# A rebuilt attention stage that takes expert 0 into its periods

**Profile.** How to read it: one execution, slowest core, us unless ns; L and a number is a source line. 1 busy time by engine, 2 the same in 40 slices (tenths; PEclk the granted TensorE clock), 3 DMA queues, 4 the chain that set the end, 5 groups by cost and what they waited for, 6 DMA issues and landing times.

```text
span 2386.3 us, 38280 instructions
## 1 busy us (share of the span) xinstructions
PE 2292.4 (96%) x14262; PEld 1943.2 (81%) x14262; DVE 775.0 (32%) x1352; ACT 558.1 (23%) x1037; POOL 514.7 (22%) x407
## 2 busy tenths in 40 slices
PE   7998989889999999999999999999999999999996
PEld 5797988777888888888888888888888888788885
DVE  5787877452222222222222222222222221311111
ACT  3443443411121121121112112112111211322221
POOL 3222212111031131022113113113112210522321
PEclk9988989999999999999999999999999999999998
DMA  9655533301020020001001002001000100100000
GB/s 177 93 82 82 82 55 81 94 3 48 5 62 9 9 62 5 8 27 43 9 7 59 9 9 62 9 9 43 22 9 14 56 9 4 53 14 13 13 19 21
DMA packets 235518, 88.89 MB, mean 37 GB/s; under 512 B 180144, under 2 KB 228272, under 8 KB 235440
## 3 DMA queue, kind: packets, MB, share of 16 engines
q1 hardware_dynamic: 235440, 87.79, 16.7%
HBM read 76.66 MB, written 11.11 MB: 37 GB/s over the span
## 4 chain that ended last, share of the span: by engine, by line
PE 77%; DVE 1%; issue 1%; DMA 0%; SPq 0%; POOL 0%; ACT 0%; DVEq 0%; ACTq 0%; POOLq 0%
PE mbank L1093 32%; PE mbank L1107 32%; PE mbank L1264 8%; PE mbank L1279 4%; DVE sums L1031 0%; DVE x_lo L1226 0%; DMA early<-p_rows 0%; POOL early L951 0%; DMA stage<-v3o 0%; DMA p_rows<-by_token 0%; DVE early L1015 0%; DVE h_lo L1006 0%; SPq L905 0%; SPq L909 0%; DVE x_hi L1229 0%
## 5 line engine op out<-in xcount | busy, mean ns | idle before, releaser
L1006 DVE SCALAR_TENSOR_TENSOR h_lo<-mbank,h_hi 128x512 fp32r<-128x512 f32 x384 | 265.4, 691 | 963.8 <-ACT h_hi L980 963.7
L980 ACT ACTIVATE h_hi<-mbank 128x512 fp32r<-128x512 f32 x384 | 229.5, 598 | 1266.0 <-PE mbank L1093 1266.0
L1093 PE MATMUL mbank<-x_hi,w_hi 128*128 x1152 | 450.7, 391 | 12.0 <-DVE h_lo L1006 10.6
L1093 PE MATMUL mbank<-x_lo,w_hi 128*128 x1152 | 450.3, 391 | 0.0
L1093 PE MATMUL mbank<-x_hi,w_lo 128*128 x1152 | 450.3, 391 | 0.0
L1107 PE MATMUL mbank<-h_hi,w_lo 128*128 128x512 f32 x1152 | 448.6, 389 | 0.0
L1107 PE MATMUL mbank<-h_hi,w_hi 128*128 128x512 f32 x1152 | 448.6, 389 | 0.0
L1107 PE MATMUL mbank<-h_lo,w_hi 128*128 128x512 f32 x1152 | 448.3, 389 | 0.0
L951 POOL TENSOR_TENSOR early<-early 128x512 f32 (+1 forms) x144 | 182.5, 1298 | 1119.9 <-DVE early L1015 1093.7
L1093 PEld LDWEIGHTS mbank<-x_hi,w_hi 128*128 128x128 f32 x1152 | 217.4, 189 | 58.4 <-issue 13.4
L1093 PEld LDWEIGHTS mbank<-x_lo,w_hi 128*128 128x128 f32 x1152 | 217.6, 189 | 45.4
(11 more groups left out here) (158 smaller groups left out, 2178.5 us busy)
## 6 DMA issues: line engine op xcount, KB each, us to landing
stage<-in_moe_w_dram SPq DMA_DIRECT2D x128, 192.0 KB, 2.6
early<-p_rows SPq DMA_DIRECT2D x48, 256.0 KB, 3.3
k_pad<-in_k_dram SPq DMA_DIRECT2D x12, 384.0 KB, 6.5
k_raw<-in_k_dram SPq DMA_DIRECT2D x24, 192.0 KB, 5.0
q_pad<-in_q_dram SPq DMA_DIRECT2D x12, 384.0 KB, 7.1
v_raw<-in_v_dram SPq DMA_DIRECT2D x24, 192.0 KB, 4.6
x_rows<-y SPq DMA_DIRECT2D x96, 48.0 KB, 2.1
early<-x_rows SPq DMA_DIRECT2D x6, 768.0 KB, 6.2
```

The lines of the kernel that those rows point to most:

```text
L980: act.activation(h_hi[:, f % RING], banks[f % 2][:], ACT.Relu).then_inc(high_h, 1)
L1006: dve.scalar_tensor_tensor(h_lo[:, f % RING], banks[f % 2][:], 0.0, h_hi[:, f % RING].bitcast(F32), ALU.max, ALU.subtract).then_inc(low_h, 1)
L1093: mm = pe.matmul(banks[f % 2][:], w[:, f, rows], x[:, k, tile], start=first, stop=(k == K - 1 and x is xl))
```

**Old kernel.**

| what | value |
|---|---|
| median time | 2384.89 us |
| profiled execution: its own time, its span | 2387.98 us, 2386.3 us |
| PE busy over the span | 2292.4 us (96%) |
| DVE, ACT, POOL busy over the span | 775.0, 558.1, 514.7 us |
| 200 to 300 us, attention: PE, DVE, ACT busy; granted clock | 93.06, 78.78, 50.12 us; 0.91 |
| 460 to 520 us, around the first expert tile: PE busy; clock | 51.61 us; 0.91 |
| 600 to 2000 us, expert tiles: PE, DVE busy; clock | 1400.0, 317.7 us; 1.00 |

**Task.**

```python
# attention: B=4, H=8, S=768, D=48
for t in range(S):
    y[:, :, t] = q_t @ state
    state += b_t * outer(k_t, v_t - k_t @ state)      # k_t of length one
# mixture of experts: x (3072, 384), 8 experts, inner width 1024
P = exp(x @ w_gate - max); 8 rounds: P /= rows; P /= columns; P *= N / E
for e in range(8):
    out += P[:, e:e+1] * (relu(x @ w1[e]) @ w2[e])
# bilinear layer
result = (((out @ v1) * (out @ v2)) @ v3) @ v_out
```

**Modification.** The attention is rewritten in 64-row form. Keys and queries are turned in pairs of heads (`KT`, `QT`); the gram (`GR`) and gate (`GA`) products are 64x64, two heads side by side; the composition of the inverse (`C1`, `C2`) works on 32x32 blocks. Each recurrence stage handles 8 pairs at once in one of three PSUM banks that all small work shares in a fixed order. The outputs (`Y`) are made already turned (48 rows by 64 steps) and copied by DMA inside SBUF into `x_sb`; ScalarE and GpSimd split them into `x01`, so the stage after the attention goes away. The period's logits (`LG`) are made in the period. The weights of expert 0 are loaded and split in the prologue. In period g, tile g-1 goes through expert 0: the recurrence of both chunks comes first, and all makes and uses follow it, between the preparation of the periods to come. Results of these tiles and their split inputs go to DRAM and return later. Tile 5 follows the last period; expert 0's shares are applied afterwards by GpSimd (18 products of 128x512). Experts 1 to 7 and the bilinear layer keep their form.

```diff
+STEPS = (("make", 0), ("make", 1), ("make", 2), ("use", 0), ("make", 3), ("use", 1), ("make", 4), ("use", 2),
+         ("make", 5), ("use", 3), ("make", 6), ("use", 4), ("make", 7), ("use", 5), ("use", 6), ("use", 7))
...
     @block.tensor
+        def by_pair(out, width, i, *terms):
+            for p in range(8):
+                for n, (lhs, rhs, depth, rows_out) in enumerate(terms):
+                    for h in range(2):
+                        rows = slice(h * HALF, h * HALF + depth)
+                        mm = pe.matmul(out[h * HALF:h * HALF + rows_out, p * width:(p + 1) * width], lhs(rows, p), rhs(rows, p),
+                                       start=(n == 0), stop=(n == len(terms) - 1))
...
+        def body(g):
+            for c in range(GROUP):
+                residuals(g, c)
+                writes(g, c)
+                outputs(g, c)
+                updates(g, c)
+            steps(g, range(6))
+            if g + 1 < GROUPS:
+                turn("QT", g + 1)
+                steps(g, (6,))
+                products("GA", g + 1, q_turned)
+                steps(g, (7, 8))
+                compose("C1", g + 1)
+                steps(g, (9,))
+                compose("C2", g + 1)
+                steps(g, (10,))
+                if g + 2 < GROUPS:
+                    turn("KT", g + 2)
+                    steps(g, (11,))
+                    products("GR", g + 2, k_turned[:, g % 2])
+                    steps(g, (12, 13))
...
+                logits(g)
+                steps(g, (14, 15))
...
     @block.vector
+            def between(j):
+                if j == 0:
+                    subtract(g, 0)
+                if j == 2:
+                    subtract(g, 1)
+                if j == 9:
+                    update(g, 0)
+                if j == 10:
+                    update(g, 1)
+                if j == 11:
+                    subtract(g, 2)
+                if j == 13:
+                    subtract(g, 3)
+                if j == 19:
+                    update(g, 2)
+                if j == 20:
+                    update(g, 3)
+                if j == 22:
+                    low(0)
+                if j == 25:
+                    low(1)
+                if j == 28:
+                    low(2)
+            if g + 1 < GROUPS:
+                invert(g + 1, between)
+                low(3)
+                give(g + 1)
+                low(4)
...
+                    norms(g + 2, range(4))
+                low(5)
...
+                    norms(g + 2, range(4, NORM))
+                low(6)
...
+                    take(g + 2)
+                low(7)
```

More of the change, by code:

```diff
@@ L42, with bank_order, fill, place @@
 LAG = 2
-def attention(nc, q, k, v, beta, x_rows, v3, v_out, v3o, w1, w2, early):
+NORM = 12
+INV = 2 * (BLK - 1) + 2
+LOADS = 32
+X_PARTS = 10
+X_LOADS = 16 * X_PARTS
+STEPS = (("make", 0), ("make", 1), ("make", 2), ("use", 0), ("make", 3), ("use", 1), ("make", 4), ("use", 2),
+         ("make", 5), ("use", 3), ("make", 6), ("use", 4), ("make", 7), ("use", 5), ("use", 6), ("use", 7))
+def bank_order():
+    order = []
+    def fill(kind, g, numbers):
+        order.extend((kind, g, i) for i in numbers)
+    for kind, n in (("KT", 4), ("GR", 4), ("QT", 4), ("GA", 4), ("C1", 2), ("C2", 2)):
+        fill(kind, 0, range(n))
+    fill("KT", 1, range(4))
+    fill("GR", 1, range(4))
+    for g in range(GROUPS):
+        for c in range(GROUP):
+            for kind in ("R", "T", "Y", "U"):
+                fill(kind, g, (2 * c, 2 * c + 1))
+        if g + 1 < GROUPS:
+            for kind, n in (("QT", 4), ("GA", 4), ("C1", 2), ("C2", 2)):
+                fill(kind, g + 1, range(n))
+        if g + 2 < GROUPS:
+            fill("KT", g + 2, range(4))
+            fill("GR", g + 2, range(4))
+        fill("LG", g, (0,))
+    return order
+def place(g):
+    return (g + 2) % TILES
+ORDER = bank_order()
+AT = {op: n for n, op in enumerate(ORDER)}
+BY_DVE = ("R", "U")
+def made_by(kind, g, i):
+    return AT[kind, g, i] + 1
+def act_by(kind, g, i):
+    return sum(op[0] not in BY_DVE for op in ORDER[:AT[kind, g, i] + 1])
+def dve_by(kind, g, i):
+    return sum(op[0] in BY_DVE for op in ORDER[:AT[kind, g, i] + 1])
+def attention(nc, ctx, q, k, v, beta, w_gate, w1, w2, v3, v_out, v3o_rows, x_kept, y_kept):
     def by_slot(a):
@@ new lines, in attention @@
+    by_expert = sb("by_expert", [128, E, TS])
+    by_token_sb = sb("by_token", [128, E * TS])
+    with ExitStack() as first:
+        v_out_sb = sb("v_out_sb", [128, FC, DM], scope=first)
+        v3_sb = sb("v3_sb", [128, 2, FC * 128], scope=first)
+        v3_turned = sb("v3_turned", [128, 2, FC * 128], scope=first)
+        v3o_sb = sb("v3o_sb", [128, 2, DM], scope=first)
+    h_hi = sb("h_hi", [128, RING, T], F32R)
+    h_lo = sb("h_lo", [128, RING, T], F32R)
+    x01 = sb("x01", [128, 2, 2, K, T], F32R)
@@ new lines, in attention, with tmp @@
+    with ExitStack() as early:
+        def tmp(name, shape, dt=F32):
+            return sb(name, shape, dt, early)
+        k_turned = tmp("k_turned", [128, 2, SLOTS, CHUNK])
+        q_turned = tmp("q_turned", [128, SLOTS, CHUNK])
+        gates = tmp("gates", [128, SLOTS, CHUNK])
+        t_turned = tmp("t_turned", [128, SLOTS, CHUNK])
+        gram = tmp("gram", [128, SLOTS, BLK])
+        d_turned = tmp("d_turned", [128, SLOTS, BLK])
+        tokens = tmp("tokens", [128, B * H, HALF])
+        l_prob = tmp("l_prob", [128, BLK, BLK])
+        k_raw = tmp("k_raw", [128, 2, SLOTS, D])
+        v_raw = tmp("v_raw", [128, SLOTS, D])
+        cross = tmp("cross", [128, SLOTS, BLK])
+        d_prob = tmp("d_prob", [128, BLK, BLK])
+        prod = tmp("prod", [128, BLK * BLK // 4])
+        delta = tmp("delta", [128, PAIRS, D])
+        state = tmp("state", [128, PAIRS, D])
+        y_turned = tmp("y_turned", [128, PAIRS, CHUNK])
+        x_sb = tmp("x_sb", [128, K, T])
+        square = tmp("square", [128, PAIRS, D])
+        ident = tmp("ident", [128, 128])
+        earlier = tmp("earlier", [128, 128])
+        mask = tmp("mask", [128, CHUNK])
+        norm = tmp("norm", [128, 7, SLOTS])
+        length = tmp("length", [128, 2, SLOTS])
+        b_hat = tmp("b_hat", [128, SLOTS])
+        b_raw = tmp("b_raw", [128, 2, SLOTS])
+        b_prob = tmp("b_prob", [128, BLK])
+        gate = tmp("gate", [128, K, E])
+        apart = tmp("apart", [128, 264])
+        ye = tmp("ye", [128, K, T])
@@ new lines, in attention @@
+    d_natural = gram
+    x_rest = sb("x_rest", [128, TILES - 2, 2, K, T], F32R)
+    stage1 = sb("stage1", [128, RING, K * 128])
+    stage2 = sb("stage2", [128, RING, DM])
+    acc = sb("acc", [128, K, N])
+    scaled = sb("scaled", [128, K, T])
+    p_wide = sb("p_wide", [128, 2, T])
+    p_first = sb("p_first", [128, 2, T])
+    banks = [ctx.enter_context(nc.psum_tensor(f"bank{i}", [128, 512], F32)) for i in range(8)]
+    w_stage = [x_sb[:].rearrange("q k t -> q (k t)").rearrange("q (s n) -> q s n", s=RING),
+               ye[:].rearrange("q k t -> q (k t)").rearrange("q (s n) -> q s n", s=RING)]
@@ new lines, in attention, with w_piece @@
+    v3o_stored = [sem(f"v3o_stored{i}") for i in range(2)]
+    w_loaded = [sem(f"w_loaded{i}") for i in range(2 * RING)]
+    w_high, w_low = sem("w_high"), sem("w_low")
+    g1_done, g2_done, high_h, low_h = sem("g1_done"), sem("g2_done"), sem("high_h"), sem("low_h")
+    low1, low2, scaled_ready = sem("low1"), sem("low2"), sem("scaled_ready")
+    block = ctx.enter_context(nc.Block())
+    def w_piece(i):
+        f = i // 2
+        return w_stage[i // RING % 2][:, i % RING], ((w2_hi, w2_lo) if i % 2 else (w1_hi, w1_lo)), f
@@ new lines, in _, with values, ones, give_turned @@
+    @block.gpsimd
+    def _(pool):
+        def values(g):
+            pool.wait_ge(v_loaded, 64 * g + 64)
+            pool.wait_ge(norm_step, NORM * g + NORM)
+            pool.tensor_tensor(v_raw[:], v_raw[:], length[:, g % 2].unsqueeze(2).to_broadcast([128, SLOTS, D]),
+                               ALU.mult).then_inc(v_ready, 1)
+        def ones(g):
+            if g:
+                pool.wait_ge(inv_ready, 2 * g)
+            pool.memset(d_prob[:], 0.0).then_inc(ones_zero, 1)
+            pool.wait_ge(ones_zero, g + 1)
+            pool.memset(d_prob[:].rearrange("q i j -> q (i j)")[:, 0:BLK * BLK:BLK + 1], 1.0).then_inc(ones_ready, 1)
+        def give_turned(g):
+            pool.wait_ge(inv_ready, 2 * g + 1)
+            if g:
+                pool.wait_ge(made, made_by("T", g - 1, 3))
+            else:
+                pool.wait_ge(turned_zero, 1)
+            for a in range(4):
+                rows, cols = slice(a * BLK, (a + 1) * BLK), slice(a % 2 * BLK, (a % 2 + 1) * BLK)
+                pool.tensor_copy(t_turned[rows, :, cols], d_turned[rows]).then_inc(t_copied, 1)
+                pool.wait_ge(t_copied, 4 * g + a + 1)
+        def masks(g):
+            for c in range(GROUP):
+                slots = slice(c * PAIRS, (c + 1) * PAIRS)
```

(161 more changed lines are left out.)

1393 lines of the change are left out of this document (623 added, 770 removed).

**After the run.** The kernel now needs 0.63% more time.

| | before | after |
|---|---|---|
| median time | 2386.29 us (6 runs) | 2400.68 us (6 runs) |
| ratio, 95% interval | | 1.0063 (1.0047 to 1.0078) |
| span of the profiled execution | 2386.3 us | 2398.3 us |
| PE busy | 2292.4 us | 2245.9 us |
| expert tiles in their steady run | from 560.8 us (tile 2 of expert 0) | from 668.5 us (in tile 0 of expert 1, which began at 638.5 us) |

What follows compares the result with a forecast made beforehand. TensorE was taken to bound the kernel, with short waits for VectorE and ScalarE in the attention. Attention ending at 573 us plus 1727 us for the tiles and bilinear layer behind it gave 2300 us, range 2245 to 2360 us.

Steps and rivals of the forecast that it cites:

- the term of 1403 + 324 = 1727 us: Behind the attention: 43 expert tiles take 1403 us, the rest, mostly the bilinear layer, 324 us; half step 2.04 us.
- Recurrence begins at 108 us, the attention ends at 573 us.: Attention: start 108 us, first period 52, three full ones 267, fifth 80, last 66; sum 573 us.
- full periods: Attention periods with a tile: 84 us, plus 5 for waits, shared banks and half clock, so 89 us each.
- Both chunks of the recurrence: Recurrence in a period: fewer, larger groups bring both chunks to 28 to 30 us, from some 16.4 us a chunk.
- TensorE bounds the attention with short waits; it has few holes to hide tiles in.: Attention periods: TensorE sets the pace, VectorE needs some 48 us and ScalarE 35; the 32.6 us tiles are only moved.
- the stage behind the attention disappears: Between attention and steady expert tiles: the turning and splitting stage and thin stretch of waits, 440 to 561 us, go away.
- The strongest way to a slower time: Periods: half steps late in VectorE's list leave TensorE waiting at half clock, 107 us a period, near 2395 us; slower 0.09.

**Why the prediction was wrong.**

Forecast were 2300 us and 3.6% faster; measured were 2400.7 us and 0.6% slower. The step that failed is the term of 1403 + 324 = 1727 us for all that stands behind the attention, the last tile of expert 0 (tile 5), the 42 tiles of experts 1 to 7 and the bilinear layer. It measured 1845 us. The main cause is what two pieces of the rewrite did outside the rewritten attention, which the forecast priced at nothing. GpSimd's turns between two kinds of work cost 69 us, and a shift of 32 bytes in the place of x and h, against the weights, cost 47 us. With the column sums moved apart from the weight splits the kernel took 2332.0 us; with the 32 bytes made good as well it took 2285.2 us, 4.2% less than before. Both losses mended, the forecast of 2300 us would have been 15 us too high.

- "With 43 tiles behind the attention 1403 + 324 us remain." This step failed. It took 2.04 us a half step (9 matmuls) from the kernel before for code whose matmuls are the same; the changed kernel takes 2.10 us, since the small tiles between the weights and x and h make their distance 32 bytes modulo 512. 43 tiles x 16 x 0.06 us are 41 us; the tiles inside the periods and the bilinear layer add the rest. Putting the distance back to a multiple of 512 bytes took 2332.0 to 2285.2 us. In the kernel before, shifting x and h by 32 bytes against the weights made it 47 us slower (2434.7 us), shifting the weights by 32 bytes against x 48 us (2435.7 us), and shifting all together changed nothing (2386.8 us).
- The same step assumed that the tiles follow the attention without a gap. The last tile of expert 0 took 85 us instead of 34 us, and the three tiles behind the attention 171 us instead of 101 us. Six of the eight column sums of the normalisation stood between weight splits in GpSimd's list. Each turn there and back takes some 13 us in which VectorE and then TensorE wait. The kernel before did its column sums in a row. Moving the sums behind the splits gave 69 us; an addition of 8 columns ahead of each sum in the kernel before cost 66 us.
- "Recurrence begins at 108 us, the attention ends at 573 us." The end was 553.5 us, and that it came 20 us early is the balance of larger errors. The recurrence began late (first product at 119.6 us, first subtraction at 128.7 us) and the first period lasted 69 instead of 52 us, together 38 us too late. But full periods took 75 to 79 instead of 89 us, and with the last two that is 57 us less. Both chunks of the recurrence took about 22 us, not 28 to 30.
- "TensorE bounds the attention with short waits; it has few holes to hide tiles in." As built, TensorE is indeed busy 75.5 of the 78.2 us of a full period. But that the tiles are only moved is wrong. With 29.4 us of a tile's matmuls left out a period still took 70.2 us, so only 8 us of them lengthened it. The rest fills time in which TensorE would otherwise idle (12 us, mostly behind VectorE's split of the hidden layer) or run at a lower clock (9 us). A period without most of a tile's matmuls, 70 us, is longer than the 59 us of the kernel before: taken without the tile the rewritten period is slower, and it gains by what it hides.
- The forecast that the stage behind the attention disappears held. Counted back from the steady tiles, the experts in effect began at 495.5 us before (560.8 less two tiles of 32.64 us); with both losses mended they go on at about 552 us with five tiles (163 us) done. So the gain should be 495.5 - 552 + 163, about 107 us, and the span of that version is 2279.5 us, 107 us below 2386.3.
- The strongest way to a slower time was said to be a period of 107 us by waits for VectorE, ending near 2395 us. The time came out close to it by another road: the periods were under 79 us. A number that agrees shows nothing about the mechanism.

That the recurrence runs unbroken is no cause of the loss: with a half step put into each of its two chunks the kernel took 2409.05 us, 8 us more.

**What to carry to other kernels.**

Price what the rewrite does around its subject too: for every engine, compare the new order of its list with the old one, above all where GpSimd's all-reduce and its ordinary arithmetic come to alternate, and keep each kind in one run. Compare the length of one unchanged, repeated step (here 9 matmuls, 2.04 against 2.10 us) before anything else; if it moved, look at the addresses. Here small tiles between the weights and TensorE's moving operands did it, and padding their sum to a multiple of 512 bytes mended it. A time near a rival's forecast is no evidence for the rival until its own quantity, here the period, is measured.

**What the runs showed of the hardware.**

- Matmuls of 512 columns with a 128x128 weight load each run at 226.7 ns apiece (2.04 us for 9) or at 233.3 ns (2.10 us), by the distance of the moving operand from the weights in a partition of SBUF: 0 modulo 512 bytes gives the fast one, 32, 96, 128, 448 and 480 the slow one, and 64 lies between (2.06 us, as much as one slow matmul in three would make). The place of both together does not matter (2386.8 us against 2385.6). The cause and the exact period stay open.
- GpSimd loses about 5.9 us from an elementwise operation on two tensors to an all-reduce over partitions and about 7 us back, at each turn, alike for an addition of 128x8 (0.19 us) and a split of 128x384 (1.0 us). Its rows show it as idle time, mostly with the releaser "issue". A memset between two all-reduces paid neither.
- A TensorE that has less to do need not finish sooner: with 147 us of matmuls taken out of the periods the kernel gained 40 us, since in a period the granted clock fell from 0.96 to 0.77 and the idle time rose from 2.8 to 15.1 us.
